# Splitting the first head's second batch on three engines, and the mid scores in another place

**Profile.** One profiled execution on the slowest core, in us unless ns is written; L12 is line 12 of the kernel. 1 busy time (PEld: TensorE's weight loads), 2 busy tenths in 40 slices (PEclk: granted clock), 3 DMA queues, 4 the chain that ended last, 5 costly groups with the idle time before them and its releaser, 6 DMA issues.

```text
span 608.0 us, 12473 instructions
## 1 busy us (share of the span) xinstructions
PE 589.3 (97%) x3739; PEld 351.6 (58%) x3740; DVE 313.5 (52%) x658; ACT 267.1 (44%) x440; POOL 187.5 (31%) x164
## 2 busy tenths in 40 slices
PE   8899999999999999999999999999999999999994
PEld 7678787777777877768333333333485333333333
DVE  5457565657566666657324872876674211311111
ACT  4556565556566565530144444444102444444410
POOL 4686534435261900001111121122112022222223
PEclk9999999999999999999999999999999999999998
DMA  8979917262622054002999787890856798951111
GB/s 202 291 176 259 207 41 159 56 142 44 156 47 58 1 160 174 21 12 58 391 415 352 319 315 283 327 322 26 308 183 227 266 314 326 322 180 44 45 52 62
DMA packets 42636, 111.60 MB, mean 184 GB/s; under 512 B 16020, under 2 KB 16020, under 8 KB 41536
## 3 DMA queue, kind: packets, MB, share of 16 engines
q1 hardware_dynamic: 38528, 99.03, 51.4%
q0 software_dynamic: 4080, 12.22, 5.8%
HBM read 102.68 MB, written 12.06 MB: 189 GB/s over the span
## 4 chain that ended last, share of the span: by engine, by line
PE 88%; DVE 4%; issue 3%; DMA 2%; ACT 2%; POOL 1%; DVEq 0%; POOLq 0%; SPq 0%; ACTq 0%
PE psum L931 40%; PE psum L700 15%; PE psum L714 12%; PE psum L748 10%; PE psum L918 4%; PE psum L781 3%; PE psum L760 1%; PE psum L744 1%; DVE probs L1210 1%; ACT probs L1047 1%; DMA qraw<-in_q_dram 1%; PE psum L933 1%; PE psum L839 1%; DMA xraw<-moe_in,rows_in 1%; DMA xraw<-moe_in,idx_x 1%
## 5 line engine op out<-in xcount | busy, mean ns | idle before, releaser
L931 PE MATMUL psum<-w1ring,XT 128*64 x304 | 134.5, 595 | 0.8 <-ACT XT L1154 0.4
L931 PE MATMUL psum<-w2ring,HT 128*64 x336 | 133.7, 552 | 1.6 <-DVE wright L319 1.6
L933 PE MATMUL psum<-wright,XT 128*64 128x512 f32 x304 | 134.5, 595 | 0.0
L933 PE MATMUL psum<-wright,HT 128*64 128x512 f32 (+1 forms) x336 | 133.7, 552 | 0.0
L1210 DVE TENSOR_SCALAR_CACHE_REDUCE probs<-psum 128x1152 f32<-128x1152 f32 x72 | 97.6, 1357 | 62.5 <-PE psum L700 62.5
L1047 ACT ACTIVATE probs<-probs,nmax 128x1152 f32<-128x1152 f32 x72 | 90.7, 1260 | 45.6 <-DVE probs L1210 45.6
L700 PE MATMUL psum<-KT,QT 128*128 128x384 f32 x480 | 101.9, 350 | 3.0 <-DVE probs L1210 1.8
L931 PEld LDWEIGHTS psum<-w2ring,HT 128*64 128x64 f32 x336 | 45.9, 137 | 83.6 <-issue 79.5
L700 PEld LDWEIGHTS psum<-KT,QT 128*128 128x128 f32 x480 | 80.2, 188 | 15.0 <-issue 7.9
L931 PEld LDWEIGHTS psum<-w1ring,XT 128*64 128x64 f32 x304 | 40.1, 137 | 79.8 <-issue 79.8
L714 PE MATMUL psum<-ident,probs 128*128 128x128 f32 x648 | 82.0, 275 | 1.1 <-ACT probs L1047 0.6
(11 more groups left out here) (166 smaller groups left out, 602.2 us busy)
## 6 DMA issues: line engine op xcount, KB each, us to landing
w1ring<-in_moe_w_dram SPq DMA_DIRECT2D x64, 512.0 KB, 6.2
w2ring<-in_moe_w_dram SPq DMA_DIRECT2D x64, 512.0 KB
qraw<-in_q_dram SPq DMA_DIRECT2D x30, 288.0 KB, 10.1
kraw<-in_k_dram SPq DMA_DIRECT2D x14, 576.0 KB, 9.1
V<-in_v_dram SPq DMA_DIRECT2D x8, 576.0 KB, 4.0
moe_in<-zero SPq DMA_DIRECT2D x9, 256.0 KB, 3.1
wnext<-in_next_w_dram SPq DMA_DIRECT2D x1, 2304.0 KB, 16.0
out_dram<-moe_in SPq DMA_DIRECT2D x1, 2304.0 KB
```

The costliest lines, as they stand in the source:

```text
L931: pe.matmul(psum[0:GRAIN, b, 0:width], lhs[:, c * P:c * P + GRAIN], left, start=first, stop=last, skip_group_check=True)
L933: return pe.matmul(psum[GRAIN:P, b, 0:width], lhs[:, c * P + GRAIN:(c + 1) * P], wright[k][:, cols], start=first, stop=last, skip_group_ch ...
```

**Timings so far.**

| | us |
|---|---|
| median of 3 runs (lowest, highest) | 610.04 (609.83, 611.33) |
| span of the profiled execution | 608.0 |
| TensorE busy in the span | 589.3 (97%) |
| TensorE in the chain that ended last | 88% |
| granted TensorE clock, 0 to 340 us (share of full) | 1.00 |
| batch 0: query sum, high cast (VectorE, L1338, L1341) | 0.82, 0.48 |
| batch 0: low part, key low part (VectorE, L1343, L1346) | 0.82, 1.35 |
| batch 0: VectorE's last step starts, ends | 8.35, 9.70 |
| batch 0: key cast, query copies up (ScalarE, L1121, L1123, L1125) | 1.15, 0.72, 0.72 |
| batch 0: ScalarE's last copy starts | 8.36 |
| batch 1: GpSimd starts, when its rows have landed (L525) | 9.03 |
| batch 1: query sum, high cast, key cast (GpSimd, L525, L528, L529) | 2.10, 0.72, 1.14 |
| scores of tile 0 start; VectorE takes its maximum (L1210) | 9.76; 11.11 |
| first exponential starts (ScalarE, L1047) | 12.51 |
| filling matmuls before the turns (20 instructions, L839) | 15.01, for 2.39 |
| turns 3, 4 of head 0 (8 matmuls, L714) | 18.04, for 1.10 |
| VectorE copies turn 4 (L1217) | 19.18, for 0.69 |
| ScalarE waits, then exponential of MID | 23.38, for 1.26 |
| scores of head 1, tile MID, start | 38.02 |
| idle time of TensorE, 38 to 260 us | 0.05 |

**Reference program.**

```python
q_pool = q.reshape(B, H, S // 2, 2, D).mean(axis=3)
scores = scale * np.matmul(q_pool, k.transpose(0, 1, 3, 2))
scores = scores - np.max(scores, axis=-1, keepdims=True)
attn = np.exp(scores)
attn = attn / (np.sum(attn, axis=-1, keepdims=True) + 1e-09)
attn_out = np.matmul(attn, v).astype(np.float32)
# x = attn_out as 1152 rows of 512; x = moe(x); x = moe2(x)
```

**Change tried.**

- VectorE, after batch 0's split and before its first maximum, sums batch 1's queries and casts the high part.
- ScalarE, before the first four exponentials, casts batch 1's keys and copies the high query part up.
- GpSimd makes the low query part, copies it up, and makes the low key part.
- TensorE computes tile MID's scores before the first turns, after 4 filling `keep_busy` calls in place of 10. They wait for the maxima of tiles 0 to 2 only, since tile 3's scores lie in the other PSUM banks.
- The semaphore `first_step[1]` ends at 3 in place of 4.

```diff
@@ gpsimd
-            pool.wait_ge(pads_ready, 4)
-            pool.wait_ge(first_loaded[1], 32)
             low, up = slice(0, HALF), slice(HALF, P)
             kcols, qcols = first_cols(1)
-            nc.gpsimd.tensor_tensor(qraw[0][low, 0, qcols], qraw[0][low, 0, qcols], qraw[0][low, 1, qcols], ALU.add
-                                    ).then_inc(first_step[1], 1)
-            pool.wait_ge(first_step[1], 1)
-            nc.gpsimd.tensor_copy(QT[0][low, 0, qcols], qraw[0][low, 0, qcols]).then_inc(first_step[1], 1)
-            nc.gpsimd.tensor_copy(KT[0][low, kcols], kraw[0][low, kcols]).then_inc(first_step[1], 1)
-            pool.wait_ge(first_step[1], 3)
+            pool.wait_ge(first_step[1], 2)
             nc.gpsimd.tensor_tensor(QT[0][low, 1, qcols], qraw[0][low, 0, qcols], QT[0][low, 0, qcols].bitcast(F32),
                                     ALU.subtract).then_inc(first_lo[1], 1)
             pool.wait_ge(first_lo[1], 1)
+            nc.gpsimd.tensor_copy(QT[0][up, 1, qcols], QT[0][low, 1, qcols].bitcast(F32)).then_inc(first_cut[1], 1)
+            pool.wait_ge(first_hi_ready, 2)
             nc.gpsimd.tensor_tensor(KT[0][up, kcols], kraw[0][low, kcols], KT[0][low, kcols].bitcast(F32), ALU.subtract
                                     ).then_inc(first_step[1], 1)
-            pool.wait_ge(first_step[1], 4)
+            pool.wait_ge(first_step[1], 3)
@@ tensor
-                wait(pe, max_ready, max(n - 1, 0) if isinstance(h, int) and h == 0 and t < MID else n)
+                wait(pe, max_ready, max(n - 1, 0) if isinstance(h, int) and h == 0 and t <= MID else n)
...
                     turn_tiles(0, h, 0, 2)
-                    scores(h, par, MID)
                     turn_tiles(0, h, 2, 4)
...
             for t in range(MID):
                 scores(0, 0, t)
-            keep_busy(10, MISC)
+            keep_busy(4, MISC)
+            scores(0, 0, MID)
             head(0, 0)
@@ scalar
             nc.scalar.copy(QT[0][up, 1, qcols], QT[0][low, 1, qcols].bitcast(F32)).then_inc(first_cut[0], 1)
+            kcols, qcols = first_cols(1)
+            act.wait_ge(first_loaded[1], 32)
+            nc.scalar.copy(KT[0][low, kcols], kraw[0][low, kcols]).then_inc(first_hi_ready, 1)
+            act.wait_ge(first_step[1], 1)
+            nc.scalar.copy(QT[0][up, 0, qcols], qraw[0][low, 0, qcols]).then_inc(first_cut[1], 1)
             for t in range(MID):
                 exponentiate(0, t)
-            kcols, qcols = first_cols(1)
-            act.wait_ge(first_step[1], 1)
-            nc.scalar.copy(QT[0][up, 0, qcols], qraw[0][low, 0, qcols]).then_inc(first_cut[1], 1)
-            act.wait_ge(first_lo[1], 1)
-            nc.scalar.copy(QT[0][up, 1, qcols], QT[0][low, 1, qcols].bitcast(F32)).then_inc(first_cut[1], 1)
             head(0, 0)
@@ vector
+            kcols, qcols = first_cols(1)
+            dve.wait_ge(first_loaded[1], 32)
+            nc.vector.tensor_tensor(qraw[0][low, 0, qcols], qraw[0][low, 0, qcols], qraw[0][low, 1, qcols], ALU.add
+                                    ).then_inc(first_step[1], 1)
+            dve.wait_ge(first_step[1], 1)
+            nc.vector.tensor_copy(QT[0][low, 0, qcols], qraw[0][low, 0, qcols]).then_inc(first_step[1], 1)
             for t in range(MID):
                 maximum(0, t)
             head(0, 0)
```

More of the change, by code:

```diff
@@ L415, in _ @@
             sp.wait_ge(first_step[0], 3)
-            sp.wait_ge(first_step[1], 4)
+            sp.wait_ge(first_step[1], 3)
             for b in range(B):
@@ L687, in scores @@
                     if t >= MID:
-                        pe.wait_ge(first_step[1], 4)
+                        pe.wait_ge(first_step[1], 3)
                         pe.wait_ge(first_cut[1], 2)
```

**Predicted.** The prediction took GpSimd's cut of head 1, ending at 36.57 us, as the limit: at most 1.45 us gained, about 1.4 expected. So 610.0 - 1.4 = 608.6 us, between 607.8 and 610.2.

**Effect.** New time over old: 0.9956, so close to no change.

The changed kernel took 607.33 us (median of 5 runs, 607.0 to 608.73) where the kernel before took 610.04 us: the ratio is 0.9956, 95% interval 0.9945 to 0.9967, so 2.0 to 3.4 us were gained. The forecast was 608.6 us with a range from 607.8. The span of the profiled execution is 605.5 us.

A forecast was written before the change was run, and what follows sets the result against it.

The forecast's parts named there:

- That the mid scores hang on ScalarE's copies: Head 0: the chain runs from four exponentials through ScalarE's two copies (0.73 and 0.63 us) to MID's scores at 19.62.
- The start of the mid scores: Head 0 on TensorE: GpSimd's low keys end near 16.3 us, filling matmuls near 16.0, so MID's scores start at 16.3.
- From there to the mid maximum: Head 0: scores until 18.6 us, then 1.1 and 0.7 us with VectorE's turn 4 copy; maximum about 20.5, not 21.98.
- The cap of 1.45 us by GpSimd's cut of head 1: Before head 1: the cut starts when rows land at 21.95 us, ends at 36.57, so at most 1.45 us is gained.
- That what is saved ahead of head 1 is the whole gain: From 38 us on TensorE has no idle time, so the saving, about 1.4 us, should last to the end.
- The rival, that the clock falls: Ahead of tile 5's scores: a 1.3 us gap halves the clock for some 5 us; 3 us net loss, 612 us.

**Why the direction was right and the size too small.**

The main cause: the scores of tile MID (the tile with the last queries of both batches) no longer wait for ScalarE's two copies, which stood behind its four exponentials, nor for the first turns. They start at 16.27 us in place of 19.62, the mid maximum at 20.13 in place of 21.98, and head 1's first scores at 36.30 and 36.17 (two traces) in place of 38.02 and 38.01. From there to 260 us TensorE is idle for 0.15 us in all, so the gain stays: the first expert layer's first row gather is issued at 279.91 and 279.74 in place of 281.61 and 281.58. That is 1.7 to 1.8 us of the whole gain of 2.7 us (610.04 to 607.33). Single changes, each trace counted from the landing of batch 0's rows, part these 1.7 to 1.8 us: the split on three engines alone gives 0.73, the new order with all 10 filling calls kept 0.25 more, and the six calls fewer 0.7 to 0.85 more.

- **That the mid scores hang on ScalarE's copies, and that both halves of the change are needed: right.** With the split alone (mid scores still behind the turns) head 1 started only 0.73 us earlier, and the time was 1.1 us less. With the order alone the mid scores still waited for the copies and the kernel was slower, 613.24 us, ratio 1.0045 [1.0029, 1.0060].
- **The start of the mid scores: right, by two errors that cancel.** The forecast had 16.3 us, the trace 16.27. The forecast let GpSimd's low keys end at 16.3 and the scores start at once; they ended at 16.06, and the scores started 0.21 us behind them.
- **From there to the mid maximum: mis-sized.** The forecast added 2.34 us of scores, 1.1 of turns and 0.7 of copy and rounded up to 20.5, a gain of 1.5. Measured were 2.18 from the scores' start to the turns' start, 1.07 to the copy and 0.61 to the maximum: 20.13, a gain of 1.85. The durations shown for groups that follow each other overlap. The Trainium skill (Perfetto Trace Analysis, Summary: the profiler window per engine type) says that a matmul's end in the profile is estimated and that its start is the start of its operand read; the overlap here, 2.34 shown and 2.18 to the next start, is in line with that. VectorE's copy overlaps too: 0.69 shown and 0.61 to the maximum.
- **The cap of 1.45 us by GpSimd's cut of head 1: failed.** The cut was taken to start at 21.95 us, as in the one trace at hand, and so to end at 36.57. Its start is the landing of a transfer, and it was 21.64 in a second trace of the kernel before and 21.66 and 21.33 in two of the changed one. There the cut ended at 36.24 and 35.93. With head 1's rows loaded ahead of head 0's values the cut ended at 34.94 us, 1.5 us before it was needed, and the time did not change (607.45 us). So it cost the changed kernel 0 to 0.16 us in these traces. It does bind a step further on: with the mid maximum moved ahead of a copy, TensorE stood 1.49 us waiting for the cut and the time was 607.8 us; with the load moved too it was 605.86.
- **That what is saved ahead of head 1 is the whole gain, with nothing changed behind attention: failed by 0.37 us.** In the second expert layer's routing VectorE reads TensorE's counts 0.37 us sooner in every kernel that has two more instructions early in VectorE's program. Two memsets and two met waits added there to the kernel before, without any of the change, did the same (7.52 to 7.15 us from the first count to the row gather). This term can't be read from the profile of before. That such an early addition shifts a wait some 430 us later is shown; through what mechanism is not, and that it is the place of the later instructions in the program is a guess.
- **The rest is open.** Head 0 and the routing give 1.8 + 0.37 = 2.2 of 2.7 us. The median span of the runs fell by 2.4 (607.9 to 605.5), and the time beyond the span, which no row shows, from about 2.1 to 1.8 us. The 0.2 us left in the span has the size of what transfers vary by: the first row gather took 4.18 and 3.76 us in two traces of the kernel before, 3.81 and 3.91 in the changed one. The 0.3 us beyond the span are unexplained: they spread from 1.8 to 3.1 us over the runs of the kernel before, and from 1.7 to 2.8 with the split alone.
- **The rival, that the clock falls: it didn't, but the danger was real.** With 4 filling calls TensorE waited at most 1.3 us at a time and the granted clock was 1.00. In the kernel with the order alone it waited 3.55 us, the clock fell within that wait and was 0.50 from 19 to 25 us, and the mid scores took 4.18 us in place of 2.34; with 18 filling calls in that wait they took 2.32, and head 1 started 2.6 us sooner. The Trainium skill (TensorE: Matmul & The Clock Gate, What's actually happening) says that the clock follows how busy the engine has lately been; this agrees.

The forecast was 608.6 us and the time 607.33, so 1.3 us were missing. Of these 0.4 were the gain of head 0, put at 1.4 where it was 1.8: the chain was sized at 1.5, and a cap taken from one landing time stood at 1.45. Another 0.37 were the routing, put at nothing, and 0.5 are open. The range went down to 607.8. The gain of head 0 alone would have left the time at 608.2, inside it; what carried it out were the 0.37 us of the routing and the open 0.5, for which the forecast had nothing. By the interval of the ratio the changed kernel takes 606.7 to 608.0 us, so the range's end is not clear of the noise.

**What to carry to other kernels.**

A limit that is set by a transfer's landing is only as sharp as the landing: here it moved by 0.3 us between traces of one kernel, which was the whole distance between "capped" and "free". Add up starts, not durations, along TensorE's chain, and when a step is moved ahead, check first that its operands are made ahead too: with its operands ready the move ahead, six filling calls fewer with it, gained another 1.1 us at most, and without them it lost 1.5 us and 2.6 more at the lower clock. Filling work that stood in a wait must shrink with the wait: here it held more of the gain than the order did. Below 0.1% of a kernel's time, what an early edit does to a wait far behind it can be as large as the effect (0.37 us here), so add the same number of idle instructions to the kernel before as a control.

**What the runs showed of the hardware.**

- Two more instructions and two met waits early in VectorE's program took 0.37 us off a wait some 430 us later: VectorE's read of TensorE's counts came 0.79 us after the first count's start in place of 1.16, in all eight traces with them and in none of the four without. One of the eight is the kernel before with nothing else added.
- In a wait of 3.55 us without a matmul the granted clock fell to 0.50 and stayed there for the first 5.4 us of matmuls behind it (19.6 to 25 us); behind waits of up to 1.49 us in the same stage it was 1.00.
- Moving 576 KB of values behind head 1's rows in the queue brought the rows 1.3 us earlier (20.32 us in place of 21.66), less than half of the 3 us that had been expected.
- The landing of head 1's rows was between 21.33 and 22.11 us in the ten traces that have the loads in their old order.
